# Scores of a local-attention block: three rounded products per head, or one full-precision product

## What was changed

The scores are one product per head, from the loaded float32 tile, in place of three products of rounded parts. The rounding of q and k by ScalarE, the subtraction by GpSimd and VectorE, and their tiles (`qk_hi`, `stage_lo`, `early_hi`) are gone. The scores wait for the load of their group, no more for `qk_lo_done`. `W_EARLY` goes from 3 to 5: GpSimd rounds and subtracts five weight pieces before the dense products, one after another.

```diff
-W_EARLY = 3
+W_EARLY = 5
...
-        stage_lo = sb("stage_lo", [P, STAGES, PIECE], F32R)
+        stage = sb("stage", [P, STAGES, PIECE])
...
             def scores(G):
-                hi, lo = hi_place(G), group_place(stage_lo, w_lo, G)
-                pe.wait_ge(qk_lo_done, G + 1)
+                qk = group_place(qkv, w_loaded, G)
+                if AHEAD <= G < NG:
+                    pe.wait_ge(early_in[G - AHEAD], 16)
+                else:
+                    pe.wait_ge(qkv_in[G % AHEAD], 16 if G < AHEAD else 16 * (G // AHEAD))
                 if G > 0:
                     pe.wait_ge(masked, G)
                 for pair in range(HG // 2):
-                    for q, k in ((hi, hi), (hi, lo), (lo, hi)):
-                        for odd in range(2):
-                            d = slice(odd * DH, (odd + 1) * DH)
-                            mm = pe.matmul(ps_s[0:QP, odd, pair * P:(pair + 1) * P], q[d, pair * QP:(pair + 1) * QP],
-                                           k[d, K_OFF + pair * P:K_OFF + (pair + 1) * P],
-                                           start=(q is hi and k is hi), stop=(q is lo), skip_group_check=True)
+                    for odd in range(2):
+                        d = slice(odd * DH, (odd + 1) * DH)
+                        mm = pe.matmul(ps_s[0:QP, odd, pair * P:(pair + 1) * P], qk[d, pair * QP:(pair + 1) * QP],
+                                       qk[d, K_OFF + pair * P:K_OFF + (pair + 1) * P],
+                                       start=True, stop=True, skip_group_check=True)
                 mm.then_inc(scores_ready, 1)
...
-            def split_qk(G):        
...
-                nc.scalar.activation(hi_place(G), group_place(qkv, w_loaded, G)[:, 0:V_OFF], ACT.Copy).then_inc(qk_hi_done, 1)
...
-            dve.wait_ge(qk_hi_done, 1)
-            nc.vector.tensor_tensor(stage_lo[:, 0, 0:V_OFF], qkv[:, 0, 0:V_OFF], hi_place(0).bitcast(F32), ALU.subtract
-                                    ).then_inc(qk_lo_done, 1)
...
-            def subtract_qk(G):
-                pool.wait_ge(qk_hi_done, G + 1)
-                nc.gpsimd.tensor_tensor(group_place(stage_lo, w_lo, G)[:, 0:V_OFF], group_place(qkv, w_loaded, G)[:, 0:V_OFF],
-                                        hi_place(G).bitcast(F32), ALU.subtract).then_inc(qk_lo_done, 1)
...
-            for G in range(2, NG + 2):
-                subtract_qk(G)
-                if 4 <= G < 4 + W_EARLY:
-                    split_early(G - 4)
+            for i in range(W_EARLY):
+                split_early(i)
```

More of the change, by code:

```diff
@@ L101, in build @@
         w_loaded = sb("w_loaded", [P, 2 * SET * PIECE], F32, place)
-        stage = sb("stage", [P, STAGES, PIECE], F32, place)
         place.close()
         w_lo = sb("w_lo", [P, 2 * SET * PIECE], F32R)
-        stage_lo = sb("stage_lo", [P, STAGES, PIECE], F32R)
+        stage = sb("stage", [P, STAGES, PIECE])
         ident = sb("ident", [P, P])
@@ L121, in build @@
         qkv = stage
-        qk_hi = sb("qk_hi", [P, V_OFF], F32R, phase1)
         probs = sb("probs", [QP, HG, P], F32, phase1)
@@ L144, in build @@
         cmp18 = u_sb[0:1, :, :].rearrange("p r n -> p (r n)")[:, 0:NE * (N // P)].rearrange("p (e k) -> p e k", e=NE)
-        early_hi = g_hi[:, :, :].rearrange("p r n -> p (r n)")[:, 0:V_OFF]
         early_probs = u_sb[0:QP, :, :].rearrange("p r n -> p (r n)")[:, 0:HG * P].rearrange("p (h k) -> p h k", h=HG)
@@ L179, in build @@
         early_in = [sem(f"early_in{i}") for i in range(NG - AHEAD)]
-        qk_hi_done = sem("qk_hi_done")
-        qk_lo_done = sem("qk_lo_done")
         scores_ready = sem("scores_ready")
@@ L256, in group_place @@
             return ring[:, G % AHEAD, :]
-        def hi_place(G):
-            return early_hi if G < NG and G % 2 else qk_hi[:, :]
         def probs_place(G):
@@ L733, in round_ @@
                         probs_of(G + 1)
-                        if G + 2 < GROUPS:
-                            split_qk(G + 2)
                     if c > 0 and st in steps_of(c)[0]:
@@ L743, in _ @@
             act.wait_ge(half_set, 1)
-            split_qk(0)
-            split_qk(1)
             for G in range(NG + 1):
-                if G + 2 <= NG:
-                    split_qk(G + 2)
                 if G == NG:
                     copy_turned(G - 1)
-                    split_qk(NG + 1)
                 probs_of(G)
@@ L1142, in round_ @@
                         subtract_g(n - 1)
-                    if st % 2 == 0 and n > 0 and c < last and G + 1 < GROUPS:
-                        subtract_qk(G + 1)
                     if c == 0 and W_EARLY + st < 2 * SET:
@@ L1148, in round_ @@
                         dispatch(c - 1)
-            pool.wait_ge(qk_lo_done, 1)
-            subtract_qk(1)
-            for G in range(2, NG + 2):
-                subtract_qk(G)
-                if 4 <= G < 4 + W_EARLY:
-                    split_early(G - 4)
+            for i in range(W_EARLY):
+                split_early(i)
             for c in range(NCHUNK):
```

## The program it belongs to

```python
# q, k, v: (4, 8, 576, 64); scale = 1/8; window 32; dilation 4
scores = scale * np.matmul(q, k.transpose(0, 1, 3, 2))
rel = pos[:, None] - pos[None, :]
mask_plain = (rel >= 0) & (rel < 32)                       # heads 0 to 3
mask_dil = (rel >= 0) & (rel < 128) & (rel % 4 == 0)       # heads 4 to 7
scores = np.where(masks, scores, -1e9)
attn = softmax(scores)                                     # along the keys
x = (attn @ v) as (2304, 512)
h = x @ w_in; x = (h * tanh(softplus(h))) @ w_out          # 512 -> 2048 -> 512
# then top-1 routing over 8 experts: relu(x @ w1[e]) @ w2[e], 512 -> 1024 -> 512, times two gates
```

## Where the time went without the edit

| | |
|---|---|
| Time, median of 3 runs | 833.01 us (832.96 to 833.53) |
| Profiled execution: its own time, its span | 831.16 us, 829.4 us |
| Busy: TensorE, VectorE, ScalarE, GpSimd | 785.6, 516.8, 416.9, 305.9 us |
| Chain of work that ended last: TensorE, ScalarE, GpSimd, VectorE | 88%, 4%, 2%, 2% |
| TensorE busy between 60 and 500 us | 439.4 us of 440 |

### Profiler output for the unedited kernel

The page is one execution under the profiler, slowest core; times in us unless marked ns, Lnnn a source line. Parts: engine busy times, 40 slices in busy tenths (PEclk is TensorE's granted clock), DMA queues, the critical chain, the costliest instruction groups (busy, mean ns, idle before and its releaser), DMA issues.

```text
span 829.4 us, 13647 instructions
## 1 busy us (share of the span) xinstructions
PE 785.6 (95%) x4624; PEld 667.5 (80%) x4625; DVE 516.8 (62%) x1090; ACT 416.9 (50%) x996; POOL 305.9 (37%) x238
## 2 busy tenths in 40 slices
PE   5799999999999999999999999848999999999995
PEld 4688888888888888888888989737888888888883
DVE  5756665567556755675566344358586667767752
ACT  6688867666766676667665555513223113113000
POOL 5478733334333432243223213425415054154100
PEclk9999999999999999999999999869999999999998
DMA  9941111112111211111100301239263635634110
GB/s 334 318 136 36 36 36 36 36 36 75 36 36 37 73 37 36 36 61 49 36 2 14 127 1 39 102 109 346 92 225 105 202 138 181 213 135 145 51 39 25
DMA packets 33636, 78.82 MB, mean 95 GB/s; under 512 B 3920, under 2 KB 4720, under 8 KB 33584
## 3 DMA queue, kind: packets, MB, share of 16 engines
q1 hardware_dynamic: 18096, 36.06, 14.2%
q10 hardware_dynamic: 12368, 31.82, 11.4%
q0 software_dynamic: 3120, 10.26, 3.2%
HBM read 65.75 MB, written 12.37 MB: 94 GB/s over the span
## 4 chain that ended last, share of the span: by engine, by line
PE 88%; ACT 4%; POOL 2%; DVE 2%; issue 2%; DMA 1%; DVEq 0%; ACTq 0%; POOLq 0%
PE acc L429 23%; PE ps_h L414 23%; PE ps_h L565 14%; PE acc L584 14%; PE ps_s L379 3%; PE acc L573 2%; PE misc L398 2%; PE ps_s L391 2%; PE misc L554 1%; ACT ps_s L672 1%; POOL w_lo L1117 1%; PE misc L440 1%; POOL w_lo L1122 1%; ACT u_sb L694 1%; PE misc L456 0%
## 5 line engine op out<-in xcount | busy, mean ns | idle before, releaser
L1127 POOL TENSOR_TENSOR g_lo<-u_sb,g_hi 128x384 fp32r<-128x384 f32 x96 | 97.0, 1011 | 288.5 <-DVE g_hi L851 288.4
L414 PE MATMUL ps_h<-xT_hi,w_hi 128*128 128x384 f32 x384 | 133.6, 348 | 1.2 <-DVE xT_lo L834 1.2
L414 PE MATMUL ps_h<-xT_lo,w_hi 128*128 128x384 f32 x384 | 129.9, 338 | 0.0
L414 PE MATMUL ps_h<-xT_hi,w_lo 128*128 128x384 f32 x384 | 129.9, 338 | 0.0
L690 ACT ACTIVATE u_sb<-u_sb 128x384 f32<-128x384 f32 x96 | 50.3, 524 | 150.4 <-DVE u_sb L840 150.3
L429 PE MATMUL acc<-w_hi,g_hi 128*128 128x512 f32 x288 | 120.3, 418 | 2.0 <-ACT rows L705 1.1
L429 PE MATMUL acc<-w_lo,g_hi 128*128 128x512 f32 x288 | 113.0, 392 | 0.0
L429 PE MATMUL acc<-w_hi,g_lo 128*128 128x512 f32 x288 | 112.9, 392 | 0.0
L840 DVE TENSOR_SCALAR u_sb<-ps_h 128x384 f32<-128x384 f32 x96 | 53.5, 558 | 92.8 <-PE ps_h L414 92.8
L1165 POOL TENSOR_TENSOR w_lo<-stage,w_hi 128x1024 f32 (+1 forms) x32 | 75.7, 2396 | 35.3 <-ACT w_hi L633 25.6
L633 ACT ACTIVATE w_hi<-stage 128x1024 f32 (+1 forms) x32 | 31.6, 1048 | 108.9 <-issue 91.0
(11 more groups left out here) (174 smaller groups left out, 1626.0 us busy)
## 6 DMA issues: line engine op xcount, KB each, us to landing
stage<-in_w ACTq DMA_DIRECT2D x32, 512.0 KB, 5.9
stage<-in_pack SPq DMA_DIRECT2D x43, 352.0 KB, 3.0
stage_w<-in_w ACTq DMA_DIRECT2D x28, 512.0 KB, 4.4
x_row<-dispatched_x SPq DMA_DIRECT2D x22, 258.0 KB, 2.7
w_loaded<-in_w_in SPq DMA_DIRECT2D x8, 512.0 KB, 8.1
w_loaded<-in_w_out SPq DMA_DIRECT2D x8, 512.0 KB, 7.6
dispatched_x<-x2T SPq DMA_DIRECT2D x8, 258.0 KB, 5.7
stage_w<-in_w SPq DMA_DIRECT2D x4, 512.0 KB, 4.9
```

What stands on the lines that cost most here:

```text
L414: mm = pe.matmul(ps_h[f % 2][:, 0:CHUNK], w[:, o:o + P], x[:, c % 2, k, :], start=(k == 0 and w is w_hi and x is xT_hi), stop=(k == KD - 1 ...
L1127: nc.gpsimd.tensor_tensor(g_lo[:, n % RING, :], u_sb[:, n % RING, :], g_hi[:, n % RING, :].bitcast(F32), ALU.subtract).then_inc(g_lo_done, 1)
```

## Timing with the edit

The kernel now needs 0.75% less time.

The changed kernel takes 827.12 us (median of 7 runs, 825.0 to 827.73) against 833.03 us (7 runs, 830.39 to 834.34); the ratio is 0.9925, 95% interval 0.9909 to 0.9942. The profiled execution took 827.01 us, its span is 825.2 us. The prediction was 827.4 us.

A forecast was written before the change was run, and what follows sets the result against it. TensorE, taken as never idle from 60 to 500 us, was held to bound the kernel. 833.0 us less 3.4 us for scores and 2.3 us at the start gave 827.3 us; predicted 827.4 us, range 823.5 to 834.

The forecast's parts named there:

- the gain from the scores: Dense part, 39 groups: four full-precision products take 0.57 us, 0.09 us less than twelve rounded ones; 3.4 us saved.
- the start: Before the dense products: first scores lose a 1.4 us wait, eight groups save about 0.1 us each; 2.3 us taken.
- The start value: Time of the kernel before, 833.0 us, from which the predicted savings were subtracted.
- The direction: Whole kernel: faster by over 0.2% at chance 0.76, within 0.2% at 0.10, slower at 0.14.
- Full-precision products in two row ranges, predicted to work side by side: Scores on TensorE: products in different row ranges overlap, so a group takes 2 x 0.213 + 0.14 = 0.57 us.
- one after another: Opposing case for the scores: no overlap, 1.0 us a group, 13 us more, about 844 us; slower had chance 0.14.
- The streaming: Scores on TensorE: 128 columns in two row ranges at four clocks of 2.4 GHz a column, 2 x 0.213 us.
- The fill and drain: Overhead added to a group's score products, 0.14 us, read from the gate product of 0.78 us.
- What ScalarE, GpSimd and VectorE are relieved of is worth nothing: From 60 to 500 us TensorE is never idle and the other engines have slack, so their saved work gains nothing.
- The two extra early weight pieces: Before the dense products: they fit in GpSimd's freed time; no separate gain was counted.

## Looking back

### Why the prediction was right

The forecast was 827.4 us, the measurement 827.12 us. That it lies within 0.3 us is luck: the gain from the scores was forecast 1.4 us too large and the start 0.3 us too large, and a gain of 1.7 us from ScalarE, put at nothing, made up for both (each as far as the last dense step). The start value helped too: 833.0 us was the median of the kernel before in some sets of runs, 831.2 us in others, while the changed kernel had 827.1 us in both of its sets. The direction does not hang on that: the intervals of the ratio are 0.9909 to 0.9942 and 0.9915 to 0.996.

- **The start, predicted 2.3 us, measured 2.0.** The main reason was right: the first scores had waited for a rounding and a subtraction though their data had landed. They now start at 4.37 us, 1.4 us earlier; each of the first groups is some 0.05 us shorter, where 0.1 was forecast; and one delay of 0.16 us by GpSimd's subtraction is gone. With the dense part turned back to three rounded products, the first dense product still started at 37.09 us, so this term belongs to the start alone.
- **Full-precision products in two row ranges, predicted to work side by side: right.** This was the step on which the sign hung. Making each score product of the 39 later groups twice added 0.436 us a group and 16.25 us up to the last dense step; one after another they would have added 33 us (39 times four products of 0.213 us, an estimate). The other order of the four products changed little (0.619 us against 0.611). The Trainium skill, "TensorE: Matmul & The Clock Gate", section "Part 3: Packing small matmuls — row/col tiling", says that small products in different tiles of the array run concurrently. The trace agrees, here for full-precision products in two row ranges.
- **Size of that term, predicted 0.09 us a group, 3.4 us; measured 0.043 us a group in the scores themselves and about 0.05 us a step, 2.0 us in all. Mis-sized by nearly half.** The streaming was right (0.436 us measured, 0.427 predicted). The fill and drain was taken as 0.14 us from the gate product with its four column ranges; for the scores it is 0.611 - 0.436 = 0.175 us. The other row that the prediction read, the attention values with two ranges like the scores, had given 0.17 us; with it the term would have been about 2.4 us in place of 3.4. And the 0.66 us of one row stood for a mean of 0.654 us. On a difference of two nearly equal numbers, 0.04 us is half of the term. Where the step's last 0.01 us (0.05 against 0.043) comes from was not traced.
- **"What ScalarE, GpSimd and VectorE are relieved of is worth nothing": wrong for ScalarE, by 1.8 us.** TensorE was taken to be never idle between 60 and 500 us, and that for proof of slack everywhere else. But its trace has 1.1 us of idle time there (438.9 us busy of 440), all of it in four waits for ScalarE's copy of the finished rows, one in each of chunks 1 to 4. Each cost over 0.4 us: some 0.28 us idle, and 0.14 us more in the dense products behind it (2.31 us for their piece of the chain against 2.17). ScalarE rounded q and k for 0.56 us directly ahead of that copy. With the rounding put back alone, the last dense step came 1.80 us later; with the rounding merely moved behind the copy in the kernel before, 1.81 us earlier. That is all of the 1.7 us that the change gained at step 3 of these chunks, so nothing of it is left for what GpSimd and VectorE were relieved of.
- **The two extra early weight pieces, predicted to fit and do nothing: right.** With three instead of five the kernel took 826.93 us, and step 3 of chunk 0 started at 51.04 us against 51.17 us.

The main cause of the measured outcome is thus threefold, up to the last dense step: 2.0 us from a start without rounding, 2.0 us from cheaper scores on TensorE, 1.7 to 1.8 us from a copy that ScalarE reaches earlier, 5.75 us together. The 5.9 us between the medians agrees with that. In the two profiled executions 4.2 us are left at the end: the lead had grown to 6.74 us by the first tokens, and the first two expert products then took 2.6 us longer (8.13 + 7.40 against 7.12 + 5.86 us). In that part TensorE is at its lower clock for a varying time: the granted clock was 0.59 and 0.72 in the stretches around the two products of the changed kernel. At the same mean clock of 0.985 the two kernels took 825.0 to 825.3 us and 831.1 to 831.5 us, 6 us apart. But 17 of the 52 executions of the kernel before whose clock is on record had a mean clock of 0.987, and none of the 13 of the changed one. So whether the change also makes the longer time at the lower clock more frequent stays open, and with it the smaller distance of 4.1 us between the medians of one set of runs.

### What to carry to other kernels

A bound engine that is 99.7% busy (438.9 us of 440) can still wait once a stage. Its few waits are to be read one by one, with what stands ahead of the releaser on its own engine: half a microsecond of harmless work in front of one copy cost 1.8 us here, and moving it is free. Whether one full-precision product beats three rounded ones can hang on the overlap alone: the four score products took 0.611 us side by side, the twelve rounded ones 0.654 us, and without the overlap the four would take about 1.03 us (an estimate, 4 x 0.213 + 0.175). When a term is a difference of two such numbers, take the overhead from the mean of many rows of the nearest form, since the error is as large as the term. Where the tail of a kernel varies by 2 us between executions, effects of that size are best read as start times of the same step in two traces.

### What was not expected of the hardware

- Full-precision products of 64 partitions in the lower and upper half ran side by side in both orders: 0.611 us alternating, 0.619 us with two and two, where two products of 384 columns on the whole array took 1.29 us.
- TensorE lost its upper clock after quite short waits. After a stretch of full work, 1.3 us of waiting for VectorE and 1.2 us ahead of the second product, with 1.1 us of transposes between, were followed by an expert product of 7.26 us instead of 5.6, with a granted clock of 0.56 from 555 to 558 us. In the kernel with unread products in the waits of the start, the lower level followed waits of 0.94 and 1.23 us between 7 and 11 us. Filling the waits behind the dense part with unread products was worth 3.3 us of the medians (827.12 to 823.87 us), and the spread of the executions fell from 2.7 us (7 runs) to 0.5 us (4 runs).
- The granted clock of the page is not to be trusted at the start. It is given as 1.00 for the first 37 us of the changed kernel, while its products there took the time of 1.2 GHz: 1.10 us for scores that later took 0.61 us, and 4.19 us for the first dense product against 2.11 us. In the kernel with unread products in the waits of the start, whose clock once rose and fell, it is given as 0.50 from 11 to 37 us for the same durations:

```profile
0.00:20.00 20.00, 11.60 (x82) 8.55 (x85) 11.70 (x28) 10.69 (x44) 10.05 (x11) 1.00 0.94 332
```

```profile
11.00:20.00 9.00, 8.61 (x60) 6.53 (x58) 6.98 (x15) 5.64 (x25) 8.78 (x5) 0.50 1.05 395
```

The first line is the changed kernel, the second the one with the filled waits; the 1.00 and the 0.50 are the granted clock. It follows that mean clocks of these two cannot be compared.
